# Sparse attention and two dense layers on one core: the first batch's masks read SBUF, and each weighing product is split over two column halves of the array

## The chip, the core and the metric

The kernel runs on one core of a Trainium2 chip. A core has TensorE (PE, the matrix array, with the loads of its stationary operand listed as PEld), VectorE (DVE), ScalarE (ACT), GpSimd (POOL) and the sync engine (SP), which issues transfers. They share a memory SBUF of 128 partitions. PE writes its results to a second memory, PSUM, in banks of 512 fp32 columns a partition; DVE and ACT read them there. The engines run side by side and wait for each other through semaphores. The metric is the device time of one execution in microseconds. The time before is 1133.21 us, the median of three runs (1133.11 to 1134.44).

## The reference

```python
batch, n_heads, seq, head_dim = (4, 8, 576, 64)
scores = scale * np.matmul(q, k.transpose(0, 1, 3, 2))
thresh = np.max(scores, axis=-1, keepdims=True) - tau
scores = np.where(scores >= thresh, scores, -1000000000.0)
scores = scores - np.max(scores, axis=-1, keepdims=True)
attn = np.exp(scores)
attn = attn / (np.sum(attn, axis=-1, keepdims=True) + 1e-09)
x = np.matmul(attn, v)          # heads joined: 2304 tokens x 512
h = x @ w_in                    # 512 -> 2048
x = (np.maximum(h, 0.0) ** 2) @ w_out
h = x @ w2_in
out = (h * np.tanh(log(1 + exp(h)))) @ w2_out
```

All arrays are fp32. Four batches of eight heads make 32 heads of 576 queries and 576 keys, with 64 values a key.

## The kernel before

**Slots.** All engines run through one list of slots `s`. In a slot each engine does its part of several tiles at different stages. The heads come in 16 pairs, each pair is 9 score tiles of 128 queries (`PER`), and the fifth of them (`MIXED`) holds the last 64 queries of one head and the first 64 of the next. The first batch is the first four pairs: 36 tiles (`WHOLE_TILES`) and 16 chunks (`WHOLE_CHUNKS`). It is computed from whole fp32 operands. The later batches are computed from operands split in a high and a low fp32r part. The first layer begins at slot 40 and shares its slots with the attention of the later batches; the second layer comes last.

**A tile of the first batch.** PE forms the scores of tile `s + 1` (L957, L960) into two banks, even tiles into `scores`, odd ones into the banks of `acc`. Each half of the keys lies on its own 64 partitions, so the two products of a tile use the upper and the lower 64 rows of the array; the mixed tile divides each of them again over two column halves, for its two heads. DVE's `row_tops` (L784) writes the negated, scaled scores to `s_neg` in SBUF and reduces them to `neg_top`. `threshold` (L793, later batches L796) adds tau. ACT's `exponential` (L634) writes `probs`. DVE's `mask` multiplies `probs` by a comparison and sums the rows: for the first batch it compares the raw scores in PSUM (L805), for later ones `s_neg` in SBUF (L809). `invert` is three small instructions (L816, L818, L820). POOL's `normalise` (L538) scales `probs`. Three slots after the scores (`LAG`) PE transposes the five blocks of 128 keys into `pT` (L982), and ACT copies them to `pt_whole` (L601, `whole_probs`).

**Weighing.** A chunk is 256 or 320 queries of one head (`CHUNK_AT`), four chunks a pair. When its last tile has been copied, PE multiplies values by transposed probabilities (L999, `weigh_whole`), key blocks 0 and 1 in one slot and 2, 3 and 4 in the next; the last two chunks do all five in one slot. The stationary operand is 128 columns wide: the 64 values of a block and, beside them, the 64 of the following block, whose results on partitions 64 to 127 nobody reads. (One block of zeros stands behind the fifth.) The trace shows every fp32 product as two records, each with a weight load. Even chunks go to the bank `outs`, odd ones to `hidden`. ACT copies the 64 result partitions to `o_sum` (L601 through `copy_rows`), and SP stores them to `x_raw` or to `x0` in HBM.

**What sets the order.** It is written out by hand in the loops at the end of each engine's block. In a slot PE does: transposes of tile s - 3, layer products, scores of tile s + 1, weighing. DVE does: mask of s - 1, `row_tops` of s, threshold of s, `invert` of s - 1. In the later batches `row_tops` stands ahead of the mask. ACT does: copy of `pT` of s - 3, exponential of s, `copy_rows`, splits. POOL does: normalise of s - 1, then splits; every third slot it splits one block of the first layer's weights (`low_weights`, L543 and L546), after ACT's copy of it. A score tile n of the first batch waits on `masked` of tile n - 2, since the mask is the last reader of its banks. SP takes its stores and loads in slot order; a load of weights waits for POOL's split of the block two before.

## Time and profile before

| | value |
|---|---|
| median of three runs | 1133.21 us |
| profiled execution: its time, its span | 1133.19 us, 1131.4 us |
| PE busy, its weight loads | 1104.0 us (98%), 1025.0 us |
| DVE, ACT, POOL busy | 765.0, 634.2, 578.6 us |
| chain that ended last | PE 86%, DVE 5%, ACT 4% |
| DMA, mean | 56 GB/s |

Busy time counts an instruction's whole duration once, so PE at 98% need not be PE at its peak. The chain of waits is followed back from the last instruction: each piece is what released the next one. What a piece costs is read from it and not from the shares of busy time, since those mix stages: the first tenth of the span is the first batch alone, with small tiles that pass through four engines; the rest is mostly layer products on PE.

### The profile page before, as it was taken

The numbers are of one execution on the slowest core, as the hardware profiler recorded it, in microseconds if no ns is written. First come the engines' busy times: TensorE is split into PE (matmuls) and PEld (weight loads), VectorE is DVE, ScalarE is ACT, GpSimd is POOL, SyncE is SP. The second block draws the span as 40 slices with busy tenths as digits, with TensorE's granted clock in tenths as the row PEclk, the third lists the DMA queues.
The fourth block names the chain that finished last, engine by engine and source line by source line (L and its number), as shares of the span: only waits on it lengthen the run. The fifth ranks groups of instructions, "written<-read, shape, count | busy, mean of one in ns | idle before, by whom it ended". The sixth has DMA issues, their size and how long they took to land.

```text
span 1131.4 us, 20959 instructions
## 1 busy us (share of the span) xinstructions
PE 1104.0 (98%) x7472; PEld 1025.0 (91%) x7472; DVE 765.0 (68%) x1975; ACT 634.2 (56%) x1214; POOL 578.6 (51%) x643
## 2 busy tenths in 40 slices
PE   6998999999999999999999999999999999999998
PEld 4666899999999999999999999988999998999897
DVE  6777777677677677776711014688787877878775
ACT  5676665656566566656533235655555555555554
POOL 4667887776777687668544446312222222222222
PEclk9999999999999999999999999999999999999999
DMA  5443322222212121122010204410101001010000
GB/s 150 133 133 92 98 64 66 60 69 61 60 51 78 42 75 54 50 68 56 18 48 15 89 7 137 129 56 1 57 1 56 1 1 57 1 56 1 29 1 28
DMA packets 72968, 63.62 MB, mean 56 GB/s; under 512 B 26016, under 2 KB 59296, under 8 KB 72864
## 3 DMA queue, kind: packets, MB, share of 16 engines
q1 hardware_dynamic: 67952, 57.27, 17.9%
q10 hardware_dynamic: 4912, 5.01, 1.3%
q8 instruction: 59, 0.97, 0.4%
q14 instruction: 45, 0.37, 0.1%
HBM read 48.10 MB, written 13.63 MB: 55 GB/s over the span
## 4 chain that ended last, share of the span: by engine, by line
PE 86%; DVE 5%; ACT 4%; issue 2%; DMA 1%; POOL 0%; SPq 0%; POOLq 0%; ACTq 0%; DVEq 0%
PE acc L131 8%; PE acc L132 8%; PE acc L133 8%; PE hidden L131 7%; PE hidden L133 7%; PE hidden L132 7%; PE pT L982 6%; PE outs L1011 3%; PE outs L1012 3%; PE scores L133 3%; PE scores L131 3%; PE scores L132 3%; PE pT L133 3%; PE pT L131 3%; PE pT L132 3%; PE scores L971 2%
## 5 line engine op out<-in xcount | busy, mean ns | idle before, releaser
L564 POOL TENSOR_TENSOR g_lo<-g,g_hi 128x384 fp32r<-128x384 f32 x96 | 98.0, 1020 | 305.6 <-ACT g_hi L601 305.6
L538 POOL TENSOR_SCALAR probs<-probs,inv_sum,flat 128x576 f32<-128x576 f32 x144 | 122.1, 848 | 116.9 <-DVE inv_sum L820 116.6
L131 PE MATMUL hidden<-x_hi,w_hi 128*128 128x256 f32 x576 | 171.3, 297 | 5.5 <-ACT rg L674 3.6
L131 PE MATMUL acc<-g_hi,w_hi 128*128 128x256 f32 x576 | 163.8, 284 | 0.0
L132 PE MATMUL acc<-g_lo,w_hi 128*128 128x256 f32 x576 | 162.9, 283 | 0.0
L133 PE MATMUL acc<-g_hi,w_lo 128*128 128x256 f32 x576 | 162.7, 283 | 0.0
L133 PE MATMUL hidden<-x_hi,w_lo 128*128 128x256 f32 x576 | 162.6, 282 | 0.0
L132 PE MATMUL hidden<-x_lo,w_hi 128*128 128x256 f32 x576 | 162.4, 282 | 0.0
L784 DVE TENSOR_SCALAR_CACHE_REDUCE s_neg<-scores 128x576 f32<-128x576 f32 x126 | 95.1, 755 | 86.8 <-PE scores L972 79.4
L554 POOL TENSOR_TENSOR rg<-rg 128x256 f32<-128x256 f32 x144 | 105.4, 732 | 77.7 <-ACT rg L674 76.9
L559 POOL TENSOR_TENSOR g_lo<-rg,g_hi 128x256 fp32r<-128x256 f32 x144 | 113.8, 790 | 11.3
L131 PEld LDWEIGHTS hidden<-x_hi,w_hi 128*128 128x128 f32 x576 | 109.6, 190 | 9.6 <-ACT rg L674 5.1
L634 ACT ACTIVATE probs<-s_neg,neg_top 128x576 f32<-128x576 f32 x144 | 110.4, 767 | 10.4 <-DVE s_neg L784 10.3
L601 ACT ACTIVATE g_hi<-g 128x384 fp32r<-128x384 f32 x96 | 50.5, 526 | 113.0 <-DVE g L886 113.0
L601 ACT ACTIVATE pt_hi<-pT 128x640 fp32r<-128x640 f32 x108 | 76.0, 704 | 66.0 <-PE pT L982 63.4
L132 PEld LDWEIGHTS acc<-g_lo,w_hi 128*128 128x128 f32 x576 | 110.5, 192 | 0.0
L133 PEld LDWEIGHTS acc<-g_hi,w_lo 128*128 128x128 f32 x576 | 110.4, 192 | 0.0
L131 PEld LDWEIGHTS acc<-g_hi,w_hi 128*128 128x128 f32 x576 | 110.4, 192 | 0.0
L132 PEld LDWEIGHTS hidden<-x_lo,w_hi 128*128 128x128 f32 x576 | 109.9, 191 | 0.0
L133 PEld LDWEIGHTS hidden<-x_hi,w_lo 128*128 128x128 f32 x576 | 109.6, 190 | 0.0
L827 DVE TENSOR_TENSOR pt_lo<-pT,pt_hi 128x640 fp32r<-128x640 f32 x108 | 88.0, 814 | 31.2 <-ACT pt_hi L601 30.9
L809 DVE SCALAR_TENSOR_TENSOR probs<-s_neg,thresh,probs 128x576 f32<-128x576 f32 x108 | 105.9, 981 | 0.7 <-ACT probs L634 0.6
(118 smaller groups left out, 3021.4 us busy)
## 6 DMA issues: line engine op xcount, KB each, us to landing
k_raw<-kT SPq DMA_DIRECT2D x48, 144.0 KB, 2.9
q_raw<-qT SPq DMA_DIRECT2D x48, 144.0 KB, 3.0
y<-w_in SPq DMA_DIRECT2D x26, 256.0 KB, 2.8
y<-w_out SPq DMA_DIRECT2D x26, 256.0 KB, 3.1
x<-y ACTq DMA_DIRECT2D x9, 512.0 KB, 2.9
x_raw<-x SPq DMA_DIRECT2D x6, 768.0 KB, 5.1
out<-y SPq DMA_DIRECT2D x18, 256.0 KB, 2.4
v_raw<-v SPq DMA_DIRECT2D x32, 128.0 KB, 2.6
```

What stands on the lines that cost most here:

```text
L131: pe.matmul(out, a_hi, b_hi, start=first, stop=False, **flags)
L132: pe.matmul(out, a_hi, b_lo, start=False, stop=False, **flags)
L133: return pe.matmul(out, a_lo, b_hi, start=False, stop=last, **flags)
L538: pool.tensor_scalar(probs[:, t, :], probs[:, t, :], inv_sum[:, t:t + 1], flat[:, t:t + 1], ALU.mult, ALU.add).then_inc(probs_ready, 1)
L554: pool.tensor_tensor(g[:, i % 2, :], r[:, i % 2, :], r[:, i % 2, :], ALU.mult).then_inc(g_ready, 1)
L559: pool.tensor_tensor(g_lo[:, i % GRING1, :], g[:, i % 2, :], g_hi[:, i % GRING1, :].bitcast(F32), ALU.subtract).then_inc(g_split, 1)
L564: pool.tensor_tensor(g2_lo[:, k % GRING, :], g2[:, k % 2, :], g2_hi[:, k % GRING, :].bitcast(F32), ALU.subtract).then_inc(g2_split, 1)
L601: return act.activation(o, i, ACT.Copy)
L634: act.activation(probs[:, t, :], s_neg[:, n % 2, :], ACT.Exp, bias=neg_top[:, t:t + 1], scale=-1.0).then_inc(exp_ready, 1)
L784: dve.tensor_scalar(s_neg[:, n % 2, :].rearrange("p (c k) -> p c k", c=2), scores_of(n)[:, :, 0:HALF], -SCALE, None, ALU.mult, ALU.min, ac ...
L809: dve.scalar_tensor_tensor(out=probs[:, t, :], in0=s_neg[:, n % 2, :], scalar=thresh[:, t:t + 1], in1=probs[:, t, :], op0=ALU.is_le, op1=A ...
L827: dve.tensor_tensor(pt_lo[:, :, at:at + P], pT_tile, pt_hi[:, :, at:at + P].bitcast(F32), ALU.subtract).then_inc(pT_low, 1)
```

## The change

The mask of the first batch takes the form of the later batches: it compares `s_neg` in SBUF. In DVE's order `row_tops` of a slot now stands ahead of the mask, and there is one form of the threshold. The scores of tile n in the first batch wait for `row_tops` of tile n - 2 and no longer for its mask. A weighing product becomes two: the 64 values of a key block are loaded into the left and into the right 64 columns of the array, and each half gets half of the chunk's queries. Results stand on all 128 partitions, the first half of the queries on 0 to 63 and the second on 64 to 127; ACT copies half as many columns on all partitions, and each chunk is stored with one transfer more. The block of zeros behind the values and its memset go.

```diff
@@ stores
 def stores_of(c):
-    return 2 if c % 4 == 2 else 1
+    return (2 if c % 4 == 2 else 1) + (c < WHOLE_CHUNKS)
@@ buffers
-        v_raw = early("v_raw", [P, 2, QT + 1, HD])
+        v_raw = early("v_raw", [P, 2, QT, HD])
-        o_sum = early("o_sum", [HD, 2, 320])
+        o_sum = early("o_sum", [P, 2, 320])
@@ sync: store(c)
-                o = o_sum[:, c % 2, :]
-                if h < HEADS and c % 2 == 0:
-                    begin = x_raw[h % 2 * HD:(h % 2 + 1) * HD, h // 2, :]
-                else:
-                    begin = x0[rows, at:at + 256]
+                if c < WHOLE_CHUNKS:
+                    w = CHUNK_AT[c % 4][2] // 2
+                    first, second = o_sum[0:HD, c % 2, 0:w], o_sum[HD:P, c % 2, 0:w]
+                    if c % 2 == 0:
+                        begin = x_raw[h % 2 * HD:(h % 2 + 1) * HD, h // 2, :]
+                        sp.dma_start(begin[:, 0:w], first).then_inc(stored[0], 16)
+                        sp.dma_start(begin[:, w:256], second[:, 0:256 - w]).then_inc(stored[0], 16)
+                    if c % 4 == 2:
+                        sp.dma_start(x0[rows, at + 512:at + 576], second[:, 256 - w:w]).then_inc(stored[0], 16)
+                    if c % 2 == 1:
+                        sp.dma_start(x0[rows, at + 256:at + 256 + w], first).then_inc(stored[1], 16)
+                        sp.dma_start(x0[rows, at + 256 + w:at + 256 + 2 * w], second).then_inc(stored[1], 16)
+                    return
+                o = o_sum[0:HD, c % 2, :]
+                begin = x0[rows, at:at + 256]
@@ POOL, at the start
-            pool.memset(v_raw[:, :, QT, :], 0.0).then_inc(v_clear, 1)
@@ ACT: copy_rows(c)
-                copy(o_sum[:, c % 2, 0:w], outs_of(c)[0:HD, 0:w]).then_inc(out_summed, 1)
+                copy(o_sum[:, c % 2, 0:w // 2], outs_of(c)[:, 0:w // 2]).then_inc(out_summed, 1)
@@ DVE: threshold(n), mask(n)
-                if n < WHOLE_TILES:
-                    dve.tensor_scalar(thresh[:, t:t + 1], neg_top[:, t:t + 1], tau1[:, 0:1], -1.0 / SCALE,
-                                      ALU.add, ALU.mult).then_inc(thresh_ready, 1)
...
-                if n < WHOLE_TILES:
-                    e = probs[:, t, :].rearrange("p (c k) -> p c k", c=2)
-                    dve.scalar_tensor_tensor(out=e, in0=scores_of(n)[:, :, 0:HALF], scalar=thresh[:, t:t + 1],
-                                             in1=e, op0=ALU.is_ge, op1=ALU.mult,
-                                             accum_out=row_sum[:, t:t + 1]).then_inc(masked, 1)
-                    return
@@ DVE: the order in a slot
             for s in range(SLOTS):
-                if 0 <= s - 1 < WHOLE_TILES:
-                    mask(s - 1)
                 if s < TILES:
                     row_tops(s)
-                if WHOLE_TILES <= s - 1 < TILES:
+                if 0 <= s - 1 < TILES:
                     mask(s - 1)
@@ PE: score_tile(n)
-                if 2 <= n <= WHOLE_TILES:
-                    pe.wait_ge(masked, n - 1)
-                if n > WHOLE_TILES:
-                    pe.wait_ge(top_ready, n)
+                if n >= 2:
+                    pe.wait_ge(top_ready, n - 1 if n <= WHOLE_TILES else n)
@@ PE: weigh_whole(c, keys)
-                values = v_raw[:, h % 2, :, :].rearrange("p k d -> p (k d)")
                 for k in keys:
-                    mm = pe.matmul(outs_of(c)[:, 0:w], values[:, k * HD:k * HD + P], pt_whole[c % 2][:, k, 0:w],
-                                   start=(k == 0), stop=(k == QT - 1))
+                    for u in range(2):
+                        mm = pe.matmul(outs_of(c)[u * HD:(u + 1) * HD, 0:w // 2], v_raw[:, h % 2, k, :],
+                                       pt_whole[c % 2][:, k, u * w // 2:(u + 1) * w // 2],
+                                       start=(k == 0), stop=(k == QT - 1))
@@ PE: second_product(i)
                 if i == 0:
-                    pe.wait_ge(masked, WHOLE_TILES)
+                    pe.wait_ge(top_ready, WHOLE_TILES)
```

PE in the first batch: score tiles (`scores` or `acc`), transposes (`pT`) and weighing products (`hidden` or `outs`, out<-moving,stationary), before:

```order
L999 MATMUL hidden<-pt_whole,v_raw 128x320 x2
L982 MATMUL pT<-ident,probs 128x128 x5
L960 MATMUL scores<-k_whole,q_whole 128x288 x2
L999 MATMUL hidden<-pt_whole,v_raw 128x320 x3
L982 MATMUL pT<-ident,probs 128x128 x5
L960 MATMUL acc<-k_whole,q_whole 128x288 x2
L999 MATMUL outs<-pt_whole,v_raw 128x320 x2
```

and now:

```order
L995 MATMUL hidden<-pt_whole,v_raw 64x160 x4
L978 MATMUL pT<-ident,probs 128x128 x5
L956 MATMUL scores<-k_whole,q_whole 128x288 x2
L995 MATMUL hidden<-pt_whole,v_raw 64x160 x6
L978 MATMUL pT<-ident,probs 128x128 x5
L956 MATMUL acc<-k_whole,q_whole 128x288 x2
L995 MATMUL outs<-pt_whole,v_raw 64x160 x4
```

Nothing changed places on PE; each weighing product became two of half the columns into 64 partitions.

DVE in the first batch with what each instruction waits for: mask (L805), `row_tops` (L784), threshold and the three of `invert`, before:

```order
L805 SCALAR_TENSOR_TENSOR probs,row_sum<-scores,thresh,probs 128x576 [waits thresh_ready,exp_ready]
L784 TENSOR_SCALAR s_neg,neg_top<-acc 128x576 [waits scores_ready]
L793 TENSOR_SCALAR thresh<-neg_top,tau 128x1 [waits top_ready]
L816 TENSOR_SCALAR safe_sum<-row_sum 128x1 [waits masked]
L818 TENSOR_SCALAR flat<-row_sum 128x1
L820 RECIPROCAL inv_sum<-safe_sum 128x1 [waits sums_safe]
L805 SCALAR_TENSOR_TENSOR probs,row_sum<-acc,thresh,probs 128x576 [waits thresh_ready,exp_ready]
```

and now (`row_tops` is L794, the mask L809, the threshold L802):

```order
L794 TENSOR_SCALAR s_neg,neg_top<-acc 128x576 [waits scores_ready]
L809 SCALAR_TENSOR_TENSOR probs,row_sum<-s_neg,thresh,probs 128x576 [waits thresh_ready,exp_ready]
L802 TENSOR_SCALAR thresh<-neg_top,tau 128x1 [waits top_ready]
L816 TENSOR_SCALAR safe_sum<-row_sum 128x1 [waits masked]
L818 TENSOR_SCALAR flat<-row_sum 128x1
L820 RECIPROCAL inv_sum<-safe_sum 128x1 [waits sums_safe]
L794 TENSOR_SCALAR s_neg,neg_top<-scores 128x576 [waits scores_ready]
```

The mask moved behind the reduction of the next tile, and its first input is `s_neg` and no longer a bank of PSUM.

## Rows read from the trace of the kernel before

**Rows 1.** Four stretches by engine: stretch, length, busy us (records); then clock, DMA share, GB/s.
```profile
6.60:99.35 92.75, 84.79 (x455) 54.04 (x451) 70.96 (x281) 63.59 (x102) 58.62 (x60) 1.00 0.47 133
99.35:112.50 13.15, 11.44 (x59) 8.90 (x60) 9.50 (x40) 8.09 (x14) 9.56 (x10) 1.00 0.30 78
...
140.00:1131.40 991.40, 981.30 (x6756) 936.62 (x6755) 665.13 (x1599) 542.12 (x1063) 484.93 (x543) 1.00 0.16 47
```

**Rows 2.** The chain of waits in the first batch: start us, us, what.
```profile
11.43 1.33 PE acc L960 x4
...
41.27 1.13 PE outs L999 x4
...
45.12 0.56 PE pT L982 x5
...
46.31 0.78 ACT probs L634
...
47.11 0.84 DVE probs L805 x2
...
47.99 0.76 PE acc L960 x4
...
53.65 0.71 ACT pt_whole L601
...
54.40 1.34 PE outs L999 x4
...
65.29 1.13 PE outs L999 x4
```

**Rows 3.** The same chain: whole and mixed score tiles, and bursts of ten records.
```profile
42.95 0.69 PE acc L960 x4
...
61.81 0.66 PE scores L957 x8
...
103.30 2.95 PE outs L999 x10
...
110.09 2.43 PE hidden L999 x10
```

**Rows 4.** DVE in order of time, one slot: start us, us, instruction, [idle before].
```profile
39.22 0.82 DVE L805 SCALAR_TENSOR_TENSOR probs<-scores,thresh,probs 128x576 f32<-128x576 f32 x1 [0.46 <-ACT probs L634]
...
41.06 0.16 DVE L820 RECIPROCAL inv_sum<-safe_sum 128x1 f32<-128x1 f32 x1
41.91 0.82 DVE L805 SCALAR_TENSOR_TENSOR probs<-acc,thresh,probs 128x576 f32<-128x576 f32 x1 [0.68 <-ACT probs L634]
```

**Rows 5.** DVE in order of time, two slots whose masks read SBUF.
```profile
108.24 0.82 DVE L809 SCALAR_TENSOR_TENSOR probs<-s_neg,thresh,probs 128x576 f32<-128x576 f32 x1
...
108.98 0.21 DVE L796 TENSOR_SCALAR thresh<-neg_top,tau 128x1 f32<-128x1 f32 x1
...
109.37 0.74 DVE L784 TENSOR_SCALAR_CACHE_REDUCE s_neg<-scores 128x576 f32<-128x576 f32 x1
...
110.74 1.47 DVE L809 SCALAR_TENSOR_TENSOR probs<-s_neg,thresh,probs 128x576 f32<-128x576 f32 x1 [0.62 <-ACT probs L634]
```

**Rows 6.** POOL in order of time, beside the last of these masks.
```profile
110.72 0.86 POOL L532 TENSOR_TENSOR v_split<-v_raw,v_split 128x320 fp32r<-128x320 f32 x1
111.58 1.33 POOL L538 TENSOR_SCALAR probs<-probs,inv_sum,flat 128x576 f32<-128x576 f32 x1
```

**Rows 7.** Masks from PSUM (L805), what DVE's idle time before them ended on, and from SBUF (L809).
```profile
L805 DVE SCALAR_TENSOR_TENSOR probs<-acc,thresh,probs x18: 817/818/819, 10.6 to 100.9; 128x576 f32<-128x576 f32 x18
...
  ACT probs L634: 20.8, 33
...
L809 DVE SCALAR_TENSOR_TENSOR probs<-s_neg,thresh,probs x108: 800/818/1469, 104.0 to 562.5; 128x576 f32<-128x576 f32 x108
```

**Rows 8.** POOL by line, 41.2 to 89.3 us: count, busy us, mean ns, idle before.
```profile
L538 POOL TENSOR_SCALAR probs<-probs,inv_sum,flat 128x576 f32<-128x576 f32 x18 | 15.1, 838 | 13.9 <-DVE inv_sum L820 13.9
L546 POOL TENSOR_TENSOR w_lo<-y,w_hi 128x512 fp32r<-128x512 f32 x3 | 3.8, 1277 | 0.0
```

## What the change does to the time

> **What bounds the kernel now.** I read the stages first, by busy time in four stretches [rows 1]. From 6.60 us (the first reduction of a score tile) to 99.35 us (the 36th) lies the first batch: 35 slots in 92.75 us, 2.65 us a slot, with TensorE (PE) busy 84.8 us of it. After 140 us PE is busy 981 of 991 us and nothing of the change runs, so what is gained ahead of that arrives whole at the end. The profiled execution took 1133.19 us around a span of 1131.4 us; the median of the runs shown is 1133.21 us, so I add to either alike.
>
> Then the chain of waits for one pair of heads, nine slots [rows 2]: from 41.27 to 65.29 us, 24.02 us, 2.67 us a slot. Most of its pieces are PE's. Weighing products (L999) stand in eight of nine slots, 1.13 or 1.34 us where it is four records. Once a pair, in the slot without a weighing, the chain leaves PE: exponential 0.78 us, mask 0.84 us, and only then the next scores at 47.99 us, since the mask must have left their PSUM bank. Two things hold the stage: PE's own work (84.8 / 35 = 2.42 us a slot) and this loop through the mask. The loop is short of slack elsewhere too: VectorE (DVE) sat idle 20.8 us in 33 waits ahead of masks [rows 7], 0.68 us ahead of the one at 41.91 us [rows 4].
>
> **Weighing.** Four records take 1.13 us and ten take 2.43 us at 256 columns, so one costs 0.217 us and a burst 0.26 us besides; at 320 columns 1.34 and 2.95 us give 0.268 and 0.27 us [rows 2, 3]. A key block is two records. A chunk is cut into bursts of four and six: 2.69 us for 256 columns, 3.22 us for 320. The 64 columns between them cost 0.051 us a record, 0.0008 us each, so half as many columns (128, 160) make 0.115 and 0.140 us. The change issues two such products where one was. If both column halves run side by side, a chunk costs 10 x 0.115 + 0.52 = 1.67 or 10 x 0.140 + 0.54 = 1.94 us: 1.02 or 1.28 us less. If they run in line, 20 records cost what 10 did, a gain of about nothing. Does the array run two column halves of the same rows at once? The mixed score tile already does something near: eight records of 64 x 64 with 288 columns took 0.66 us, where four of 64 x 128 took 0.69 us [rows 3]; in line, eight would be about 1.4 us. I take side by side, and keep the other end. In the stretch lie 12 chunks, a whole 13th and two key blocks of the 14th: 3 pairs x 4.6 + 1.02 + 4 x 0.128 = 15.3 us. PE falls to 69.5 us, 1.99 us a slot.
>
> Here the Trainium skill speaks against the change: "TensorE: Matmul & The Clock Gate", Part 3, says a weight load overlaps matmuls in flight only when it goes to other rows, and both halves use all 128 rows. By it the loads would stand in the open (last rival); by the 0.66 us of the mixed tile they don't.
>
> **Mask and tops.** The reduction moves ahead of the mask in DVE's order and the scores wait for a reduction, not for a mask. The loop of rows 2 is gone. What is late next? DVE by itself: in the second batch, which has this order, the mask starts at 108.24, the threshold at 108.98, the next reduction at 109.37 us [rows 5]; with the 0.68 us of a reduction (0.74 less the overlap with what follows) the next mask can start 1.82 us after the first, against 2.00 us of work in a slot now (39.22 to the reciprocal's end at 41.22 [rows 4]). ScalarE (ACT) has 63.6 / 35 = 1.82 us a slot [rows 1], and its copies out of the weighing bank get shorter (half the columns on all partitions), a gain off the path that I put at nothing. PE, ACT and PE again form a ring: transposes 0.56, copy 0.77 with its signals, four half records 0.72 to 0.83 us, then the next transposes: 2.05 to 2.16 us; with a slot of six records 0.56 + 0.69 + 0.95 to 1.11 = 2.20 to 2.36 us. With one slot of 1.33 us in nine this makes 2.10 us a slot, the floor of PE.
>
> **The price of a mask from SBUF.** A mask that reads its scores from PSUM took 817 to 819 ns in all 18 cases of one bank; the 108 that read them from SBUF have the same median of 818 ns but go up to 1469 ns [rows 7]. The one at 110.74 us started 0.02 us after a GpSimd (POOL) subtraction that ended at 111.58, and ended at 112.21 us: 0.63 us after it. POOL's next operation, the normalising one from 111.58 us, took 1.33 us instead of its mean of 0.84 and ended 0.70 us after the mask [rows 5, 6, 8]. So a mask with both inputs in SBUF and a POOL operation exclude each other for 0.63 and 0.70 us, and for a split of weights 1.15 us (1.27 less the same 0.12). All 36 masks of the first batch now join this. In three slots come three masks, three normalisings and one pair of splits: 3 x 0.63 + 3 x 0.70 + 2 x 1.15 = 6.3 us, with 0.1 us lost at two hand-overs 6.5 us, 2.17 us a slot. That is more than DVE's, ACT's or PE's 2.10. Who waits behind? On DVE the threshold, the sums and the next reduction; on POOL the normalising behind two splits: it is done some 4.2 us after its mask, while the transposes come two slots less 0.9 us, 3.4 us, after it. At worst PE is short 0.8 us in three slots: 7.3 / 3 = 2.43 us. I take the middle, 2.30 us, as part of that lateness is made up where POOL has no splits. 35 x 2.30 = 80.5 us instead of 92.75: 12.2 us gained. Bounds: 2.05 (no exclusion) and 2.51 us (below).
>
> The Trainium skill ("SBUF — State Buffer", Who interferes with whom) has the loser blocked for the whole instruction. Whole durations would be 3 x 0.82 + 3 x 0.84 + 2 x 1.27 = 7.5 us, 2.51 us a slot; the rows give 0.63 of the mask's 0.82, so I don't sum by it.
>
> **Behind the stretch.** The rest of chunk 13 (six records), chunk 14 (ten) and chunk 15 (ten) save 0.77 + 1.28 + 1.02 = 3.1 us of PE. Their time is on the chain (2.95 and 2.43 us [rows 3]), but PE is busy only 11.4 of 13.15 us there [rows 1] and ACT also serves keys, queries and values of the second batch. I take 2.3 us, bounds 1 and 3.1.
>
> **Small edits.** One POOL memset less at the start lies under the first loads: nothing. The 16 added stores cost sync's queue some 0.5 us each; four of a pair stand in 20 us in which that queue mostly waits for weight splits, and a chunk's store is awaited only two chunks later: nothing, and if that cover goes, 0.5 us a chunk at most. The single threshold form costs the same.
>
> Sum: 1133.2 - 12.2 - 2.3 = 1118.7 us.
>
> **Rivals.**
> Exclusion hardly bites, because the phases of DVE and POOL settle so that masks fall between: 2.05 us a slot, 21 us, and 3.1 us behind: 1109 us. For it: most of the 108 masks kept 818 ns though POOL was busy. Against: those ran in slots near 4 us. Chance 0.14.
> Exclusion over whole instructions, 2.51 us a slot: 4.9 + 2.3 us, 1126 us. For it, jitter between four engines all near 2 us. Chance 0.16.
> The halves don't run side by side, so that the division does nothing: PE stays at 2.42, with gaps some 2.50 us a slot: 5.2 us gained by the mask's loop alone, 1128 us. Against it the mixed tile; for it, half of that tile's partners stood on other rows. Chance 0.13.
> Slower: the halves run in line and each weight load stands in the open. At 0.1 us a record (of the 0.26 us around a burst) a chunk takes 20 x 0.215 + 0.5 = 4.8 us, 2.1 more; 13.4 chunks make 28 us, less PE's 8 us of idle time, with 5 us behind: 1158 us. It decides from 8 / (13.4 x 20) = 0.03 us a record on, that is from 0.145 us at 128 columns. Chance 0.05. A PE with more gaps that falls to its lower clock would end there too: four score records took 1.33 us at 11.43 us and 0.76 at 47.99 [rows 2]; granted clock 1.00 in all stretches speaks against it, chance 0.02.
>
> **Numbers.** Forecast 0.50, 1118.7 us, own range 1113 to 1124. Range 1109 to 1128: it reaches to the first rival and to the two weaker gains and leaves out what lies beyond them and the slower cases. A measurement of this kernel tells 0.2% (2.3 us) from no change. Faster 0.91, same 0.03, slower 0.06.
>
> **What would show it.** Two column halves starting within some 0.02 us; bursts of 0.7 to 0.85 and 0.95 to 1.1 us; first-batch masks with a mean near 1.0 us and some above 1.3 beside weight splits; no score tile waiting for DVE; the 36th reduction ending near 87 us; from 140 us on the same time as now. Wrong if half records stand 0.1 us apart in line, or if masks stay at 818 ns and the slot still doesn't fall under 2.4 us.

## The result and the profile after

The changed kernel takes 1125.65 us (median of four runs, 1124.93 to 1126.32) against 1133.16 us before: ratio 0.9926, interval 0.9915 to 0.9938, 7.5 us less. The forecast was 14.5 us less. The direction held and the time lies in the stated range; the gain was half of the forecast.

The profiled execution took 1126.32 us with a span of 1124.5 us. The same stretches as in [rows 1], cut at the start of the 36th reduction, which now stands at 92.86 us and stood at 99.35 us:

```profile
6.60:92.86 86.26, 72.90 (x585) 44.39 (x581) 78.74 (x278) 61.18 (x101) 62.69 (x58) 0.93 0.51 144
92.86:112.50 19.64, 15.73 (x132) 13.23 (x131) 16.46 (x55) 12.79 (x23) 19.18 (x17) 0.94 0.40 110
140.00:1124.00 984.00, 974.42 (x6704) 930.00 (x6702) 661.30 (x1589) 539.10 (x1055) 478.44 (x536) 1.00 0.16 47
```

The first batch's 35 slots take 86.26 us, 2.46 us a slot (2.65 before, 2.30 forecast). PE's busy time there fell from 84.8 to 72.9 us. DVE's rose from 71.0 to 78.7 us and fills nine tenths of the stretch. From 140 us on PE is busy 99% of the time, as before. By the start of each tile's reduction the change is 6.5 us ahead at the 36th tile and 6.6 us at the last, the 144th: all of the gain is made in the first batch, and nothing behind it.

PE in order of time (start us, us, instruction), to be read beside [rows 2, 3]:

```profile
40.02 0.66 PE L995 MATMUL outs<-pt_whole,v_raw 128*64 128x128 f32 x8
40.61 0.77 PE L978 MATMUL pT<-ident,probs 128*128 128x128 f32 x5
41.31 0.76 PE L956 MATMUL acc<-k_whole,q_whole 64*128 64x288 f32 x4
41.99 0.88 PE L995 MATMUL outs<-pt_whole,v_raw 128*64 128x128 f32 x12
```

The bursts of four and six records, 1.13 and 1.56 us before, are 0.66 and 0.88 us; eight and twelve records now do what four and six did. Taken one by one, the two halves' records start 0.007 us apart and the next pair 0.109 us later. So both column halves stream at once.

DVE and POOL around one of the long masks (beside [rows 5, 6]), and all masks that started before 95 us (count, busy us, mean ns, idle before):

```profile
43.04 1.91 DVE L809 SCALAR_TENSOR_TENSOR probs<-s_neg,thresh,probs 128x576 f32<-128x576 f32 x1 [0.16 <-ACT probs L644]
...
41.83 1.28 POOL L553 TENSOR_TENSOR w_lo<-y,w_hi 128x512 fp32r<-128x512 f32 x1 [0.68 <-ACT w_hi L611]
43.07 1.27 POOL L556 TENSOR_TENSOR w_lo<-y,w_hi 128x512 fp32r<-128x512 f32 x1
44.32 1.34 POOL L548 TENSOR_SCALAR probs<-probs,inv_sum,flat 128x576 f32<-128x576 f32 x1
```

```profile
L809 DVE SCALAR_TENSOR_TENSOR probs<-s_neg,thresh,probs 128x576 f32<-128x576 f32 x35 | 43.2, 1233 | 1.1 <-ACT probs L644 1.1
```

The mask started at 43.04 us, while POOL's first split was running until 43.11. It did not get its turn then: POOL's second split had been started at 43.07 us, and the mask ended at 44.95 us, 0.61 us after this second one (44.34 us). Taken one by one from the trace, the 36 masks of the first batch have means of 1.65 us for tiles 2, 5, 8 and so on, which meet the two splits, and of 1.10 and 0.94 us for the other two of each three. Before, all took 0.82 us [rows 7].

The wait for the mask is gone from PE, but another took its place. First PE's transposes and score tiles in the first batch before the change, then its transposes in the changed kernel (records, busy us, mean ns, idle time before them and what ended most of it), and one of these waits:

```profile
L982 PE MATMUL pT<-ident,probs 128*128 128x128 f32 x165 | 24.8, 283 | 0.8 <-POOL probs L538 0.6 <-ACT pt_whole L601 0.2
L960 PE MATMUL acc<-k_whole,q_whole 64*128 64x288 f32 x64 | 13.1, 488 | 2.4 <-DVE probs L805 2.4
L960 PE MATMUL scores<-k_whole,q_whole 64*128 64x288 f32 x60 | 11.9, 475 | 3.1 <-DVE probs L805 3.1
```

```profile
L978 PE MATMUL pT<-ident,probs 128*128 128x128 f32 x161 | 26.1, 294 | 11.7 <-POOL probs L548 11.6
...
45.71 0.55 PE L978 MATMUL pT<-ident,probs 128*128 128x128 f32 x3 [1.46 <-POOL probs L548]
```

PE no longer sits idle ahead of a score tile, where it lost 5.5 us. It now loses 11.7 us ahead of transposes, waiting for POOL's normalising. The tiles that wait are mostly tiles 1, 4, 7 and so on, whose normalising stands behind the two splits and is itself stretched from 0.82 to 1.34 us, as the one at 44.32 us; the transposes start 0.05 us after its end.

### The profile page after: what moved, and what is told of

Its sections match the earlier page's. It is cut to its first block, busy times and chain, and to the rows that moved or that the text cites. A ratio compares the mean times of both kernels' runs of the same rounds, so it can differ in the third digit from the quotient of the medians.

```text
span 1124.5 us, 21294 instructions
## 1 busy us (share of the span) xinstructions
PE 1090.5 (97%) x7632; PEld 1014.7 (90%) x7632; DVE 773.9 (69%) x1975; ACT 633.0 (56%) x1214; POOL 586.9 (52%) x642
## 4 chain that ended last, share of the span: by engine, by line
PE 79%; DVE 4%; ACT 3%; issue 2%; POOL 2%; DMA 1%; SPq 0%; POOLq 0%; ACTq 0%
PE acc L131 8%; PE acc L132 8%; PE acc L133 8%; PE hidden L131 7%; PE hidden L133 7%; PE hidden L132 7%; PE pT L978 5%; PE outs L1009 3%; PE outs L1008 3%; PE scores L133 3%; PE scores L131 3%; PE scores L132 3%; PE pT L133 3%; PE pT L131 3%; PE pT L132 3%; PE scores L968 2%
## 5 line engine op out<-in xcount | busy, mean ns | idle before, releaser
L548 POOL TENSOR_SCALAR probs<-probs,inv_sum,flat 128x576 f32<-128x576 f32 x144 | 128.2, 891 | 102.7 <-DVE inv_sum L820 102.6
L794 DVE TENSOR_SCALAR_CACHE_REDUCE s_neg<-scores 128x576 f32<-128x576 f32 x126 | 95.0, 754 | 89.3 <-PE scores L968 79.2
L809 DVE SCALAR_TENSOR_TENSOR probs<-s_neg,thresh,probs 128x576 f32<-128x576 f32 x144 | 150.1, 1042 | 1.3 <-ACT probs L644 1.1
L569 POOL TENSOR_TENSOR g_lo<-rg,g_hi 128x256 fp32r<-128x256 f32 x144 | 114.0, 792 | 11.3
L978 PE MATMUL pT<-ident,probs 128*128 128x128 f32 x720 | 105.8, 278 | 13.6 <-POOL probs L548 12.0
```

Of the source, the lines that this page charges most:

```text
L548: pool.tensor_scalar(probs[:, t, :], probs[:, t, :], inv_sum[:, t:t + 1], flat[:, t:t + 1], ALU.mult, ALU.add).then_inc(probs_ready, 1)
L569: pool.tensor_tensor(g_lo[:, i % GRING1, :], g[:, i % 2, :], g_hi[:, i % GRING1, :].bitcast(F32), ALU.subtract).then_inc(g_split, 1)
L794: dve.tensor_scalar(s_neg[:, n % 2, :].rearrange("p (c k) -> p c k", c=2), scores_of(n)[:, :, 0:HALF], -SCALE, None, ALU.mult, ALU.min, ac ...
L809: dve.scalar_tensor_tensor(out=probs[:, t, :], in0=s_neg[:, n % 2, :], scalar=thresh[:, t:t + 1], in1=probs[:, t, :], op0=ALU.is_le, op1=A ...
L978: mm = pe.transpose(pT[:, k * P:(k + 1) * P], probs[:, n % PRING, tile_at(k):tile_at(k) + P], ident[:, :])
```

## The experiments

All times are medians; ratios are to the kernel before on the same chip, with 95% intervals. "Lead at the 36th" and "at the 144th" are read from the trace: by how much the reduction of that tile starts earlier than before.

| run | us | ratio | us a slot | lead at the 36th, 144th |
|---|---|---|---|---|
| the change | 1125.65 | 0.9926 (0.9915 to 0.9938) | 2.46 | 6.5, 6.6 |
| halves_only | 1121.36 | 0.9897 (0.9882 to 0.9912) | 2.37 | 9.6, 10.1 |
| order_only | 1134.90 | 1.0014 (1.0004 to 1.0024) | 2.66 | -0.4, -1.8 |
| tops_first_psum | 1124.82 | 0.9925 (0.9910 to 0.9940) | 2.43 | 7.8, 8.9 |
| mask_first_sbuf | 1137.66 | 1.0043 (1.0028 to 1.0058) | 2.83 | -6.4, -4.7 |
| small_splits | 1114.32 | 0.9834 (0.9820 to 0.9849) | 2.09 | 19.7, 19.4 |
| small_splits_halves | 1121.58 | 0.9899 (0.9884 to 0.9914) | 2.42 | 8.0, 10.7 |
| mixed_one | 1121.88 | 0.9897 (0.9876 to 0.9917) | 2.35 | 10.3, 10.9 |
| mixed_two | 1124.31 | 0.9914 (0.9896 to 0.9932) | 2.41 | 8.0, 8.8 |
| apart | 1127.71 | 0.9944 (0.9927 to 0.9960) | 2.38 | 9.6, 4.6 |
| warm_start | 1125.82 | 0.9936 (0.9922 to 0.9951) | 2.42 | 7.5, 7.9 |
| halves_tail | 1121.61 | 0.9893 (0.9876 to 0.9910) | 2.41 | 8.7, 10.9 |
| halves_warm | 1122.02 | 0.9904 (0.9887 to 0.9920) | 2.37 | 9.9, 11.9 |

The theory after the result: the split of the weighing gives the gain, and the mask that reads SBUF takes part of it back, since it and POOL's operations exclude each other. The rivals: the new order is the gain and the split adds little; PE's clock, which fell three times, costs the rest; POOL's load alone, without any exclusion, is the bound, since normalising comes late behind the splits.

### Each part alone: halves_only and order_only

halves_only leaves DVE, the masks and the scores' wait as before and splits only the weighing. Against the changed kernel (mask and threshold have their lines of before too):

```diff
+                if 0 <= s - 1 < WHOLE_TILES:
+                    mask(s - 1)
                 if s < TILES:
                     row_tops(s)
...
+                if 2 <= n <= WHOLE_TILES:
+                    pe.wait_ge(masked, n - 1)
```

> The changed kernel with masks, threshold and order of VectorE as before (mask from PSUM ahead of the reduction; scores wait for the mask), so the split of the weighing product alone. If the split shortens TensorE's work as the changed trace shows (bursts of 0.66 and 0.88 us), only the loop reduction - exponential - mask (0.75 + 0.78 + 0.84 us) holds a slot: 2.45 to 2.5 us, masks all at 818 ns, 1126 to 1129 us. If the gain of the whole change comes from the order of VectorE alone, this run stays at 1132 to 1134 us.

It is 1121.36 us: the split alone gains 12 us, more than the whole change and it lies 4.6 us below the fastest time that was expected of it. DVE in its trace, then the exponential on ACT:

```profile
41.64 0.82 DVE L815 SCALAR_TENSOR_TENSOR probs<-scores,thresh,probs 128x576 f32<-128x576 f32 x1 [0.36 <-ACT probs L644]
...
42.38 0.76 DVE L794 TENSOR_SCALAR_CACHE_REDUCE s_neg<-acc 128x576 f32<-128x576 f32 x1
...
43.99 0.82 DVE L815 SCALAR_TENSOR_TENSOR probs<-acc,thresh,probs 128x576 f32<-128x576 f32 x1 [0.34 <-ACT probs L644]
...
44.73 0.75 DVE L794 TENSOR_SCALAR_CACHE_REDUCE s_neg<-scores 128x576 f32<-128x576 f32 x1
...
43.18 0.78 ACT L644 ACTIVATE probs<-s_neg,neg_top 128x576 f32<-128x576 f32 x1
```

From mask to mask it is 43.99 - 41.64 = 2.35 us: mask 0.74, reduction 0.68, 0.12 to the exponential, 0.78 for it and 0.03 back to the mask. The measured slot is 2.37 us. The sum of the loop comes within 0.02 us of it, so the loop through the mask paces this kernel, with all masks at 0.82 us and 0.34 us of idle time ahead of them where it was 0.68 us in [rows 4].

order_only is the opposite, the second part of the change on the kernel before:

```diff
                 if s < TILES:
                     row_tops(s)
-                if WHOLE_TILES <= s - 1 < TILES:
+                if 0 <= s - 1 < TILES:
                     mask(s - 1)
...
-                if 2 <= n <= WHOLE_TILES:
-                    pe.wait_ge(masked, n - 1)
+                if n >= 2:
+                    pe.wait_ge(top_ready, n - 1 if n <= WHOLE_TILES else n)
```

> The kernel before with reductions first and the mask from SBUF, weighing product not split. TensorE keeps 2.42 us a slot. If the exclusion of mask and GpSimd costs as in the changed kernel, masks have a mean near 1.2 us and the slot is 2.5 to 2.6 us: 1129 to 1132 us. If the split is worth nothing, this run equals the changed kernel, 1125.6 us.

It is 0.14% slower, 1134.90 us, which misses its expectation. The forecast's third rival had put a gain of 5.2 us on this part alone, and the expectation 1 to 4 us. Its first batch in the columns of [rows 1], and PE's transposes in it:

```profile
6.53:99.77 93.24, 85.00 (x450) 54.31 (x447) 75.06 (x278) 62.40 (x101) 62.63 (x58) 1.00 0.48 132
```

```profile
L968 PE MATMUL pT<-ident,probs 128*128 128x128 f32 x160 | 24.2, 284 | 6.3 <-POOL probs L538 6.1 <-ACT pt_whole L601 0.2
```

PE is busy 85.0 of 93.2 us, as before. The reductions lag 0.4 us at tiles 9, 18, 27 and 35 alike, so from tile 9 on the pace is that of before. The removed wait gave no time: PE is never idle ahead of a score tile there, where it was for 5.5 us, but 6.3 us ahead of transposes, where it was for 0.8 us. Its masks are stretched as in the change (mean 1.08 us), so this run doesn't show what the order would give without that. Both parts together are no sum: 12.0 us and -1.6 us alone, 7.5 us together.

### Which half of the second part: tops_first_psum and mask_first_sbuf

tops_first_psum is halves_only with DVE's new order; its mask reads PSUM and the scores wait for it:

```diff
-                if 0 <= s - 1 < WHOLE_TILES:
-                    mask(s - 1)
                 if s < TILES:
                     row_tops(s)
-                if WHOLE_TILES <= s - 1 < TILES:
+                if 0 <= s - 1 < TILES:
                     mask(s - 1)
```

mask_first_sbuf is the changed kernel with DVE's old order:

```diff
+                if 0 <= s - 1 < WHOLE_TILES:
+                    mask(s - 1)
                 if s < TILES:
                     row_tops(s)
-                if 0 <= s - 1 < TILES:
+                if WHOLE_TILES <= s - 1 < TILES:
                     mask(s - 1)
```

> The split of the weighing with the new order, but the mask from PSUM, so the scores of tile n wait for the mask of tile n - 2, which now stands behind a reduction. No exclusion: all masks at 818 ns. If exclusion is the price, this order is dearer only by its loop: reduction 0.69, mask 0.74, scores 0.8 us with signals, 2.3 to 2.45 us a slot, 1120 to 1124 us. If the order itself costs (later masks, later normalising, a first stall of TensorE), it comes out at 1125 us or above though no mask is stretched.

> The changed kernel with the old order on VectorE (mask ahead of the reduction), the mask still from SBUF and the scores waiting only for a reduction. If the exclusion between mask and GpSimd is the price of the second part of the change, masks keep a mean near 1.2 us and the time stays near the changed kernel, 1124 to 1127 us. If the order was the price, masks of 0.82 us come back in effect and it falls to 1121 us, that of the split alone.

With the split weighing that makes four corners: old order and PSUM 1121.4 us, new order and PSUM 1124.8, new order and SBUF 1125.65, old order and SBUF 1137.7. No corner is faster than the first. The new order with PSUM just exceeds its expectation (1124 us); its masks are all at 0.82 us, and the scores now wait for a mask that stands behind a reduction. The old order with SBUF is 16.3 us slower than with PSUM, far above what I expected, and with the same work on POOL. Its trace, two rows of DVE and one of POOL:

```profile
47.27 1.55 DVE L809 SCALAR_TENSOR_TENSOR probs<-s_neg,thresh,probs 128x576 f32<-128x576 f32 x1 [0.34 <-ACT probs L644]
...
48.75 0.75 DVE L794 TENSOR_SCALAR_CACHE_REDUCE s_neg<-acc 128x576 f32<-128x576 f32 x1
...
46.94 1.27 POOL L556 TENSOR_TENSOR w_lo<-y,w_hi 128x512 fp32r<-128x512 f32 x1
```

There each stretched mask stands in the loop of halves_only itself: 2.35 + (1.25 - 0.82), with its mean of 1.25 us, is 2.78 us, and 2.83 us was measured. The new order takes the mask out of that loop, which is why the exclusion costs so much less in the change. So the order is what makes a mask from SBUF bearable. In the new order it makes little difference where the mask reads (1124.8 and 1125.65 us, with runs that overlap): from PSUM the scores wait for it, from SBUF it is stretched. The pair is dearer than neither.

### Exclusion or load: small_splits and small_splits_halves

Both cut POOL's two splits of weights to 8 of 512 columns. The first layer reads the high part in place of the low part, so the output leaves that out.

```diff
-                pool.tensor_tensor(w_tile(w_lo, f)[:, 0:DM], w_raw(f)[:, 0:DM],
-                                   w_tile(w_hi, f)[:, 0:DM].bitcast(F32), ALU.subtract
+                pool.tensor_tensor(w_tile(w_lo, f)[:, 0:8], w_raw(f)[:, 0:8],
+                                   w_tile(w_hi, f)[:, 0:8].bitcast(F32), ALU.subtract
...
-                    mm = product(pe, hidden[:, 0:TB1], w_hi[:, cols], w_lo[:, cols],
+                    mm = product(pe, hidden[:, 0:TB1], w_hi[:, cols], w_hi[:, cols],
```

> The changed kernel with GpSimd's splits of the first layer's weights cut to 8 of 512 columns; the first layer's products read the high part in place of the low one, so its output leaves out the low part. If GpSimd and its exclusion with the mask pace the first batch and the slots behind it, the slot falls from 2.46 to 2.1 to 2.2 us, masks have a mean under 1.0 us and some 4 us more come from the slots after the batch: 1111 to 1117 us. If TensorE's clock or its own gaps pace it, the time stays within 2 us of 1125.6 us.

> The kernel with the split of the weighing alone (masks from PSUM), and GpSimd's splits of weights cut to 8 of 512 columns; the first layer reads the high part in place of the low one, so its output leaves out the low part. In the changed kernel this took 11.3 us away. If that was exclusion with the mask, here it takes only the load of GpSimd away: at most 3 us, 1118 to 1121 us. If it was GpSimd's load by itself, it takes as much here: 1110 us.

On the changed kernel the cut takes 11.3 us away, on the kernel with masks from PSUM nothing (1121.36 to 1121.58 us). First small_splits, its stretch and its masks, then the stretch of small_splits_halves:

```profile
6.58:79.70 73.12, 67.50 (x576) 41.62 (x572) 67.64 (x279) 59.63 (x100) 34.52 (x58) 1.00 0.59 168
```

```profile
L809 DVE SCALAR_TENSOR_TENSOR probs<-s_neg,thresh,probs 128x576 f32<-128x576 f32 x39 | 34.4, 881 | 1.6 <-ACT probs L644 1.5
```

```profile
6.60:91.30 84.70, 74.58 (x589) 44.91 (x586) 69.99 (x279) 62.97 (x101) 35.10 (x60) 1.00 0.53 146
```

POOL is busy 34.5 and 35.1 us in the two, so the load taken away is the same, and it counts only in the changed kernel. There masks now have a mean of 0.88 us and a slot is 2.09 us (PE busy 67.5 of 73.1 us), beside the floor of 2.10 us that the prediction gave PE. Without the splits the change would give 19.0 us; with two of them every third slot 11.3 of these are lost.

What this leaves open is how they are lost. The kernel with masks from PSUM is paced by its mask's loop at 2.4 us a slot, so it would hide a load of POOL that counts only at a faster pace. And in small_splits two things go at once: the stretch of the masks, and PE's wait for the normalising behind the splits, which falls from 11.7 to 3.0 us. That the exclusion by itself can cost as much is shown in the old order, where only the source of the mask and the scores' wait differ (16.3 us, above). How the 11.3 us in the new order divide between exclusion and splits standing ahead of a normalising no run here separates.

### Steering masks around the splits: mixed_one, mixed_two, apart

mixed_one and mixed_two (with `(1,)` in place of `(1, 2)`) let some masks read PSUM again in the changed kernel:

```diff
+def from_psum(n):
+    return n < HEADS // 2 * 9 and n % 3 in (1, 2)
...
+                if n >= 2 and from_psum(n - 2):
+                    pe.wait_ge(masked, n - 1)
```

> The changed kernel, but two of three masks of the first batch read PSUM again (those of tiles 1 and 2 of each three, which run while GpSimd has its two splits of weights), and their banks are freed by the mask; the third reads SBUF and meets at most a normalising operation. If the exclusion with the splits is the price: no mask over 1.3 us, slot 2.3 us, 1119 to 1122 us. If every SBUF mask is dear through the normalising operation too, or the loop of the PSUM masks paces alone, it is 1124 us or above, as with all masks from PSUM in this order (1124.8 us).

> The same with one of three masks from PSUM (tile 1 of each three), two from SBUF. If only the first of the two splits is met by the PSUM mask, the masks of tile 2 still wait up to 1.2 us for the second: mean of the SBUF masks above 1.1 us, slot 2.35 us, 1121 to 1124 us. If the phases shift so that both splits fall beside the PSUM mask, slot 2.2 us and 1118 us.

With tiles 1 and 2 of each three from PSUM one mask is over 1.3 us, and the mean of those from SBUF is 0.98 us: 1121.9 us, as the split alone, not told apart from it. With tile 2 also from SBUF, its twelve masks have a mean of 1.56 us, and 1124.3 us comes out. The tile whose mask meets the splits sets the difference of 2.4 us, together with the scores' wait, which moves with it.

apart puts POOL's two splits of a block in two slots:

```diff
                 if s in WEIGHTS_AT:
-                    low_weights(WEIGHTS_AT[s])
+                    low_weights_in(WEIGHTS_AT[s])
+                if s - 1 in WEIGHTS_AT:
+                    low_weights_out(WEIGHTS_AT[s - 1])
```

> The changed kernel with GpSimd's two splits of a weight block in two slots, one each, and no longer back to back. Masks that waited through both (1.9 us) should be gone, and the normalising never waits behind two splits. If these long waits pace the stage: masks' mean under 1.1 us, TensorE's first stall of 4.57 us about 1.3 us shorter, 1122 to 1124 us. If the sum of the excluded time paces it, the time stays within 0.7 us of 1125.6 us.

Inside the batch it does what was expected: masks' mean 1.02 us, the 36th reduction 9.6 us ahead and not 6.5. Behind it more than that is lost, and it ends at 1127.7 us, above both of its expectations. The chain there (start us, us, what):

```profile
95.67 1.26 PE pT L982 x5
...
99.61 0.71 PE pT L982 x5
```

Five transposes take 1.26 us at 95.67 us and 0.71 us at 99.61 us: the granted clock was 0.83 in 89.73 to 110 us, where the changed kernel has 0.94 behind its batch. The second split of each block also comes a slot later, ahead of the layer's first steps. How much of these 5 us (a lead of 9.6 us that becomes 4.6) is the clock and how much POOL is not separated.

### The clock and the loads: warm_start, halves_warm, halves_tail

In the changed kernel the granted clock fell to the half three times; in the columns of [rows 1]:

```profile
12.90:19.70 6.80, 3.31 (x17) 2.16 (x17) 3.80 (x15) 2.85 (x5) 5.04 (x5) 0.53 0.68 188
47.00:50.40 3.40, 3.23 (x17) 2.18 (x17) 2.58 (x15) 2.36 (x4) 2.36 (x3) 0.56 0.29 97
91.40:94.90 3.50, 3.07 (x17) 2.14 (x16) 3.50 (x12) 2.50 (x5) 3.31 (x5) 0.55 0.12 38
```

Before there was no such fall in the batch. The first comes while PE waits 4.57 us for a normalising operation. The row of PE, and what ACT had waited for ahead of it (us in total, times, longest):

```profile
16.39 1.33 PE L978 MATMUL pT<-ident,probs 128*128 128x128 f32 x5 [4.57 <-POOL probs L548]
...
ACT w_hi L611 <- DMA y<-w_out: 1.7, 1, 1.7
```

The first block of weights landed late, ACT's copy of it at 10.82 us and POOL's two splits stood ahead of the second tile's normalising. A lead of 2.4 us at the fourth reduction was gone at the sixth. warm_start fills that gap on PE:

```diff
+                if n == 1:
+                    pe.wait_ge(pT_high, n)
+                    for _ in range(16):
+                        pe.matmul(pT[:, 640:768], ident[:, :], ident[:, :], start=True, stop=True)
                 pe.wait_ge(probs_ready, n + 1)
```

> The changed kernel with 16 products of the identity with itself, written to an unused part of the transposes' bank, ahead of the transposes of tile 1, where TensorE sat idle 4.57 us and its granted clock then fell. If the fall of the clock costs, the granted clock stays 1.00 from 12.9 to 19.7 us, and half of the 3.3 us that TensorE worked there is won: 1123.5 to 1124.5 us. If GpSimd paces the stage, the clock stays up and the time is the same within 0.5 us of 1125.6 us.

```profile
12.90:19.70 6.80, 5.95 (x52) 5.16 (x53) 4.39 (x17) 3.00 (x6) 5.50 (x5) 1.00 0.76 192
```

```profile
13.64 3.84 PE L976 MATMUL pT<-ident 128*128 128x128 f32 x32 [1.41 <-ACT pt_whole L612]
17.32 0.71 PE L983 MATMUL pT<-ident,probs 128*128 128x128 f32 x5
```

The clock stays at 1.00 here and through the batch (second fence: PE in order of time; the whole batch is below), and the time is the same, 1125.82 us. The filling itself ran until 17.3 us, 0.9 us past the point at which the transposes started before, so a price of the clock up to about 1 us isn't excluded; the missing 7 us it is not. The batch in the columns of [rows 1]:

```profile
6.60:91.86 85.26, 73.14 (x619) 46.37 (x616) 78.08 (x278) 61.17 (x101) 64.05 (x58) 1.00 0.53 145
```

halves_warm tries the same at the start of halves_only:

```diff
+            for _ in range(7):
+                pe.matmul(pT[:, 0:P], ident[:, :], ident[:, :], start=True, stop=True)
             score_tile(0)
```

> The split of the weighing alone (1121.4 us) with seven products of the identity with itself ahead of the first scores, while TensorE waits for the first loads (5.19 us). Until 16.4 us its records run at the lower clock's length (four score records 1.33 us instead of 0.76, five transposes 1.33 instead of 0.77), some 3 us of them from 9 us on. If that start is on the path, the clock rises earlier and 1 to 2 us go: 1119.5 to 1120.5 us. If VectorE's loop or the first loads pace the start, it stays at 1121.4 us within 0.5 us.

```profile
1.65 3.35 PE L1103 MATMUL pT<-ident 128*128 128x128 f32 x14 [1.65 <-POOL ident L524]
5.06 1.33 PE L970 MATMUL scores<-k_whole,q_whole 64*128 64x288 f32 x4
...
12.64 1.32 PE L992 MATMUL pT<-ident,probs 128*128 128x128 f32 x5
...
15.16 0.77 PE L992 MATMUL pT<-ident,probs 128*128 128x128 f32 x5 [0.18 <-POOL probs L548]
```

PE works without a gap from 1.65 to 7.35 us and then with waits of 1.68 and 1.01 us, yet its records have the lower clock's length until about 14 us (1.33 us for four score records at 5.06 us): five transposes 1.32 us at 12.64 and 0.77 at 15.16. Without the filling the transposes at 15.19 us still took 1.33 us, so the clock rose somewhat earlier, and 1122.02 us is no gain. This missed its expectation.

halves_tail issues two loads of the second batch earlier: the keys ahead of the wait for the queries' split, and the values of head 9 a slot earlier:

```diff
                 if h > HEADS:
                     sp.wait_ge(k_ready, h - HEADS)
-                    sp.wait_ge(q_ready, h - HEADS)
...
+                if h > HEADS:
+                    sp.wait_ge(q_ready, h - HEADS)
...
+        LOAD_VALUES_AT = {s - (h == HEADS + 1): h for s, h in LOAD_VALUES_AT.items()}
```

> The split of the weighing alone (1121.4 us), with two loads of the second batch issued earlier: keys wait only for GpSimd's split of the keys before and not of the queries too, and the values of head 9 are loaded a slot earlier, ahead of a load of weights whose wait held the queue. The chain behind the first batch went through these loads (4.4 and 3.4 us). If they pace those slots, some 1 to 3 us go: 1118.5 to 1120.5 us. If GpSimd's work in those slots paces them (it was busy 19.9 of 22.2 us there), the time stays within 0.7 us of 1121.4 us.

The loads leave the chain, and the lead grows by 2.3 us from the 36th to the last reduction where it grew by 0.5 us, but the median is 1121.61 us, not told apart from 1121.36. Something in the first slots varies by about a microsecond between profiled executions of nearly the same program (the lead at tile 9 is 0.6 us in one and -0.3 in the other) and covers it. Whether these loads cost stays open.

## Why the prediction was right in its sign and wrong in its size

**The bound.** PE and the loop through the mask were named as the two holders of the stage. halves_only leaves the loop, and its slot is that loop to 0.02 us: shown. order_only leaves PE and keeps the pace, but with stretched masks and 6.3 us of waits for normalising, so for PE it speaks without isolating it.

**Weighing.** Side by side, as the mixed tile suggested: 0.109 us a half record of 128 columns where 0.115 was taken; bursts 0.66 and 0.88 us where 0.72 and 0.95 were. PE's busy time fell by 11.9 us and not by 15.3 in the change. Most of the rest goes with the lower clock: in warm_start, at 1.00 throughout, PE is busy 73.14 us with 3.84 us of filling in it, so about 69.3 us without, where 69.5 us were forecast; in small_splits it is 67.5 us. So the term was about right. In halves_only PE is busy 73.0 us at full clock, and where the surplus sits there isn't settled. The Trainium skill's rule on weight loads ("TensorE: Matmul & The Clock Gate", Part 3) would have put 20 loads of a chunk in the open; the records of both halves start 0.007 us apart with the loads under them, so for column halves of the same rows it doesn't hold here. Of the 15.3 us of PE's work the step alone turns 12 us into time, since the mask's loop then holds the slot.

**Mask and tops.** The floors were right: small_splits shows 2.09 us a slot beside the 2.10 forecast for PE. That taking the wait away would help held only with the splits gone: then the change is 7.3 us faster than the split alone (1114.3 and 1121.6 us). With them, of all four corners the mask from PSUM in the old order is best.

**The price of a mask from SBUF.** This is the term that was too small. I had let a waiting mask take its turn at the end of whatever POOL operation it met, 0.63 us more, and summed 6.3 us for three slots. Masks that started well ahead of that end got their turn, as those at 12.58 and 22.21 us, 0.65 and 0.68 us ahead, and the one of [rows 5, 6]. But the slots settled so that the mask of every third tile started about where the second split did. Five started 0.02 to 0.10 us ahead of the first split's end and had to let the second one by (1.86 to 1.94 us), three 0.12 us after the second had started (1.77 us). Beside this the normalising behind the splits came late, as the prediction saw, but it gave PE at worst 0.8 us of waiting in three slots and took half of that; it was 11.7 us in 35 slots, 1.0 us in three, 4.57 us of it in one early wait. The slot became 2.46 us and not 2.30, a little above the 2.43 us that the worst of these waits would have given. That is 5.7 of the 7.9 us by which the lead at the last reduction (6.6 us) falls short of the forecast of 14.5 us.

The rule of the Trainium skill ("SBUF — State Buffer", Who interferes with whom), that the loser is blocked for the whole of the other's instruction, gave 2.51 us a slot and 1126 us in the prediction, and this rival, held at 0.16, is where the time came out. The trace agrees with the blocking, but not with whole durations: a mask still ends 0.61 us behind the operation that held it. That the number fits is luck: the rival had 4.9 us gained in the batch and 2.3 us behind it, the trace has 6.5 and 0.1. What has to be added is that POOL's next operation can go first.

**Behind the stretch.** 2.3 us were forecast, nothing came. The chain after, from 95 to 116 us (start us, us, what):

```profile
95.64 1.24 POOL w_lo L553
96.88 1.75 POOL w_lo L556
98.63 2.19 POOL probs L548 x2
100.82 1.39 POOL k_lo L529
...
103.15 1.75 POOL q_split L537
...
107.04 1.24 POOL w_lo L553
108.28 1.44 POOL w_lo L556
...
112.55 3.09 DMA v_raw<-v
...
115.66 0.47 ACT v_split L611
```

PE isn't in it. POOL works without a gap on splits of weights, keys, queries and values and on normalising, then SP's queue and a load of values follow; [rows 2, 3] had PE in nearly every place. So the 3.1 us of PE's work that the split saves there lie off this path. I had seen PE busy only 11.4 of 13.15 us in that stretch and still put three quarters of the saving on the path.

**The clock.** Its fall was held at 0.02 as a way to a slower kernel. It did fall, three times, without making the kernel slower; a price over about 1 us isn't in warm_start.

**Signs in the profile.** Halves within 0.02 us, no score tile waiting for DVE, masks over 1.3 us beside splits and an unchanged rest: seen. The bursts are a little shorter than forecast (0.66 and 0.88 us), the masks' mean is 1.23 us and not near 1.0. The 36th reduction at 87 us: it was 92.9.

## What to carry to other kernels

A DVE instruction with both inputs in SBUF that stands beside a busy POOL can cost nearly a whole POOL operation more (1.1 us beside splits of 1.27 us here), and the phase at which a loop settles need not be a kind one; take the worst meeting of each period as the price, not the mean. Before a wait is taken away, look for the next one on the same engine: here PE's wait for a mask became a longer wait for the operation behind that mask. Try such a change part by part, since here one part alone gains 12 us, the other loses 1.6, and both together gain 7.5. The fastest of these kernels that computes the whole result is the split of the weighing alone, 1121.4 us.

## What the runs showed of the hardware

Two products that use all 128 rows and 64 columns each run at once: pairs of records start 0.007 us apart, 0.109 us a step for 128 fp32 columns each, weight loads hidden, where one full-width record of 256 columns takes 0.217 us.

A mask that has to wait for a POOL operation can be passed over by the next one: in the changed kernel all five that had started 0.02 to 0.10 us ahead of the first one's end were, the one at 43.04 us among them. The one at 14.82 us, 0.14 us ahead, was not, nor were those that had started 0.6 us or more ahead; in warm_start two that started 0.10 and 0.11 us ahead kept their 0.82 us.

PE's granted clock fell to half (1.2 GHz) during a wait of 4.57 us in one place, and at 47 and 91 us with waits of 1.46 and 1.45 us ahead of it; another wait of 1.45 us, at 67 us, was followed by no fall (1.00 from 66 to 74 us). In halves_warm PE's work from 1.65 us on, with waits of 1.68 and 1.01 us in it, did not bring the upper level (2.4 GHz) before about 14 us.
